# Attention, routing and two MoE layers on one core: exponentials ahead in ScalarE's step, float32 routing factors, later weights held

**Trace summary.** One profiled execution on the slowest core, in us unless ns is written; L12 is line 12 of the kernel. 1 busy time (PEld: TensorE's weight loads), 2 busy tenths in 40 slices (PEclk: granted clock), 3 DMA queues, 4 the chain that ended last, 5 costly groups with the idle time before them and its releaser, 6 DMA issues.

```text
span 511.0 us, 13409 instructions
## 1 busy us (share of the span) xinstructions
PE 444.4 (87%) x5251; PEld 362.4 (71%) x5251; DVE 289.6 (57%) x776; ACT 233.0 (46%) x584; POOL 105.9 (21%) x171
## 2 busy tenths in 40 slices
PE   4899984567777867787899999999999999999996
PEld 3677773455666656576688788888888888888884
DVE  5789775611111111136798887666666766666664
ACT  7688782021222222245566654454445445445443
POOL 6777760533222332334000000000000000000000
PEclk9899998789999999899999999999999999999999
DMA  9998898799562069765000000040000002000002
GB/s 248 258 253 261 254 369 286 286 395 361 223 256 109 21 251 337 251 231 191 0 1 1 1 0 2 0 164 1 0 2 0 1 0 84 0 0 2 0 1 82
DMA packets 31773, 66.25 MB, mean 130 GB/s; under 512 B 4208, under 2 KB 14704, under 8 KB 31728
## 3 DMA queue, kind: packets, MB, share of 16 engines
q1 hardware_dynamic: 29008, 61.30, 35.0%
q0 software_dynamic: 1472, 3.02, 1.7%
q10 hardware_dynamic: 1248, 1.31, 0.8%
HBM read 57.69 MB, written 7.93 MB: 128 GB/s over the span
## 4 chain that ended last, share of the span: by engine, by line
PE 49%; DVE 3%; DMA 1%; ACT 1%; issue 1%; SPq 0%; ACTq 0%; DVEq 0%; POOLq 0%
PE bank L1262 16%; PE bank L1264 16%; PE bank L1263 16%; PE bank L1377 1%; DMA x_tile<-x_rows 1%; DVE reduced L1087 1%; DVE reduced L1090 1%; DMA x_rows<-y_out,rows_to_store 1%; ACT h_copy L730 1%; DVE reduced L1093 0%; ACT turns L727 0%; DVE x2T L1071 0%; DVE gT_lo L1102 0%; DVE wout_lo L1057 0%; ACT turns L734 0%
## 5 line engine op out<-in xcount | busy, mean ns | idle before, releaser
L1262 PE MATMUL bank<-wout_hi,gT_hi 128*128 128x512 f32 x192 | 75.2, 392 | 3.4 <-DVE gT_lo L1102 2.9
L1262 PE MATMUL bank<-x2T,win_hi 128*128 128x512 f32 x192 | 75.6, 394 | 1.6 <-DVE x2T L1071 1.6
L1264 PE MATMUL bank<-x2T,win_lo 128*128 128x512 f32 x192 | 74.8, 390 | 0.0
L1264 PE MATMUL bank<-wout_hi,gT_lo 128*128 128x512 f32 x192 | 74.8, 390 | 0.0
L1263 PE MATMUL bank<-x2T,win_hi 128*128 128x512 f32 x192 | 74.8, 389 | 0.0
L1263 PE MATMUL bank<-wout_lo,gT_hi 128*128 128x512 f32 x192 | 74.8, 389 | 0.0
L734 ACT ACTIVATE turns<-reduced,half_pi 128x512 f32<-128x512 f32 x48 | 34.8, 724 | 71.8 <-DVE reduced L1093 71.8
L727 ACT ACTIVATE turns<-bank,quarter 128x512 f32<-128x512 f32 x48 | 33.0, 688 | 62.0 <-PE bank L1264 62.0
L1019 DVE SCALAR_TENSOR_TENSOR y_out<-bank,gate_of_slot,x_kept 128x128 f32 x18 | 6.3, 351 | 91.9 <-PE bank L1332 91.9
L1083 DVE TENSOR_SCALAR turns<-turns 128x512 f32<-128x512 f32 x48 | 20.5, 426 | 56.1 <-ACT turns L727 56.1
L1332 PE MATMUL bank<-w_slot,hidden_T 128*32 128x128 f32 x1152 | 43.7, 279 | 9.7 <-ACT hidden_T L669 7.5
(11 more groups left out here) (175 smaller groups left out, 752.2 us busy)
## 6 DMA issues: line engine op xcount, KB each, us to landing
w_slot<-weights SPq DMA_DIRECT2D x80, 512.0 KB, 6.5
k_padded<-k_T SPq DMA_DIRECT2D x8, 384.0 KB, 5.0
v_window<-v_pairs SPq DMA_DIRECT2D x8, 384.0 KB, 4.4
out<-out_stage SPq DMA_DIRECT2D x12, 256.0 KB, 2.1
q_heads<-q_T SPq DMA_DIRECT2D x7, 384.0 KB, 7.2
x_tile<-x_rows SPq DMA_DIRECT2D x10, 256.0 KB
x_rows<-x_tok SPq DMA_DIRECT2D x1, 1536.0 KB, 8.5
v_window<-v_pairs SPq DMA_DIRECT2D x16, 88.0 KB, 4.9
```

The source lines that it names most:

```text
L1262: te.matmul(out_ap, a[0], b[0], start=start, stop=False)
L1264: return te.matmul(out_ap, a[1], b[0], start=False, stop=stop)
```

**Starting point.**

- median of 3 runs: 511.08 us (509.24 to 512.89)
- profiled execution: 512.77 us, span 511.0 us
- busy share of the span: TensorE 87%, VectorE 57%, ScalarE 46%, GpSimd 21%
- first and last normalising of attention start (L517): 10.70 us, 76.21 us
- exponentials of one step (L602): four, 0.38 us each
- block sums (L1216), merge (L1223), one pair of heads: 0.86 us, 0.40 us
- ScalarE's waits for the probability transposes (view of waits, to 84 us): 17.2 us, 18 times
- row numbers done (L977): 94.59 us

**Reference program.**

```python
# 1. block-sparse attention: q, k, v of (2, 8, 768, 64); block 32, window 16
k_sum, v_sum = max of k, mean of v over blocks of 32 keys              # 24 summaries a head
scores = [where(|i - j| < 16, q k^T / 8, -1e9), q k_sum^T / 8 + log 32]
a = exp(scores - max); a = a / (sum(a) + 1e-9)
x = a @ [v, v_sum]                                                     # then x is (1536, 512)
# 2. experts: 8 of 512 -> 1024 -> 512, the best one for each token with x @ w_skip > 0
e_idx = argmax(x @ w_gate); gate = softmax(x @ w_gate)[e_idx]
x = x + gate * (relu(x @ w1[e_idx]) @ w2[e_idx])                       # skipped tokens keep x
# 3. dense layer of 512 -> 2048 -> 512
h = x @ w_in; out = (h * cos(h)) @ w_out
```

**Modification.** There are four probability buffers in place of three, and ScalarE's step begins with its exponentials and copies the transposed probabilities of three steps before after them. The first queries are loaded by SyncE's queue, and the zero rows are stored later. In routing the token numbers (tile and partition in one factor) and the gates are float32 in one part, where they were bfloat16 in two and three parts; the making of the token factors is divided between GpSimd and ScalarE by halves of the tokens; the one-hot matrix is float32. The first tile's transposes are issued ahead of the gate products. The loads of expert 3's weights (and those behind them) wait for two gathered tiles in place of one.

```diff
--- before.py
+++ after.py
...
@@ -128,7 +127,7 @@
         kpad = [at(f"k_padded{s}", a + 24 * KB + 3328 * s, [P, S + QT]) for s in range(3)]
         keys = [at(f"keys{s}", a + 34 * KB + 6 * KB * s, [P, TPP, COLS]) for s in range(2)]
         nsc = [at(f"neg_scores{s}", a + (54 + 2 * s) * KB, [P, GT, COLS]) for s in range(2)]
-        prob = [at(f"prob{s}", a + (58 + 2 * s) * KB, [P, GT, COLS]) for s in range(3)]
+        prob = [at(f"prob{s}", a + p * KB, [P, GT, COLS]) for s, p in enumerate((58, 60, 62, 9))]
         probT = [at(f"probT{s}", a + (64 + 2 * s) * KB, [P, GT, 2 * QT]) for s in range(2)]
         xT = at("xT", b, [P, PAIRS, S])
         nbias = at("neg_bias", b + 24 * KB, [P, 3, COLS])
@@ -163,14 +162,12 @@
         prod = at("products", o + 1984, [P, NT, E])
         bprod = at("base_products", o + 2368, [P, E + 1, E])
         intile = at("in_tile", b + 8 * KB, [P, NT, TCOL])
-        tileval = at("tile_values", b + 11 * KB, [P, NT, 2, TCOL], BF16)
+        tileval = at("tile_values", b + 11 * KB, [P, NT, TCOL])
         padrow = at("pad_row", b + 14 * KB, [P, 2, TCOL])
         rowf = at("row_of_slot_f", b + 14 * KB + 512, [P, 2, TCOL])
-        gtile = at("gate_tile_values", b + 15 * KB, [P, NT, GPARTS, TCOL], BF16)
+        gtile = at("gate_tile_values", b + 15 * KB, [P, NT, TCOL])
         zeros = at("zeros", o + 7072, [P, DM])
-        gparts = at("gate_parts", b + 27 * KB + 512, [P, NT, GPARTS], BF16)
-        grest = at("gate_rest", b + 27 * KB + 640, [P, NT])
-        slot1h = at("slot_one_hot", o + 4000, [P, NT, P], BF16)
+        slot1h = at("slot_one_hot", b + 19 * KB, [P, NT, P])
         xg = at("x_sorted", b, [P, CG, P])
...
@@ -339,9 +337,6 @@
             load_k(2)
             load_q(2)
             load_windows(1)
-            sp.wait_ge(zeros_ready, 1)
-            sp.dma_start(xd[NTOK:NTOK + P, :], zeros[:, :]).then_inc(zero_stored, 16)
-            sp.dma_start(xd[NTOK + P:NTOK + ZROWS, :], zeros[0:MT, :]).then_inc(zero_stored, 16)
             with nc.allow_non_contiguous_dma("small gate weights"):
                 sp.dma_start(identw[:, :, P:P + E], w_gate.rearrange("(c p) e -> p c e", p=P)).then_inc(wg_loaded, 16)
                 sp.dma_start(identw[:, :, P + E:P + E + 1], w_skip.rearrange("(c p o) -> p c o", p=P, o=1))\
@@ -360,6 +355,10 @@
                     sp.wait_ge(xps_ready, GPP * i)
                 if i + 2 < PAIRS:
                     load_windows(i + 2)
+                if i == 1:
+                    sp.wait_ge(zeros_ready, 1)
+                    sp.dma_start(xd[NTOK:NTOK + P, :], zeros[:, :]).then_inc(zero_stored, 16)
+                    sp.dma_start(xd[NTOK + P:NTOK + ZROWS, :], zeros[0:MT, :]).then_inc(zero_stored, 16)
                 if i == PPB + 1:
                     store_x(GPP * PPB, 0, TPB, 0, PPB)
             store_x(GPP * (PAIRS - 1), TPB, NT, 0, PPB - 1)
@@ -368,7 +367,8 @@
             sp.wait_ge(xps_ready, STEPS)
             for e in (2, 3, 4):
                 if e == 3:
-                    sp.wait_ge(tiles_ready, 1)
+
+                    sp.wait_ge(tiles_ready, 2)
                 if e == 4:
                     sp.wait_ge(x_stored, 16 * XSTORES)
                 for c in range(NCH):
...
@@ -511,23 +511,23 @@
                     chain(g.memset(quarter[:, :], 0.25))
                     g.memset(halfpi[:, :], float(np.pi / 2)).then_inc(consts_ready, 1)
 
-            def normalise(s, par, p3):
+            def normalise(s, par, p4):
                 pool.wait_ge(rinv_ready, s + 1)
-                pr = prob[p3][:, :, :]
+                pr = prob[p4][:, :, :]
                 g.tensor_tensor(pr, pr, rinv[:, par, :].rearrange("p (t o) -> p t o", o=1)
                                 .broadcast_to([P, GT, COLS]), ALU.mult).then_inc(p_ready, 1)
 
             for s in range(STEPS):
                 if s + GPP < STEPS:
                     make_keys(s + GPP)
-                normalise(s, s % 2, s % 3)
+                normalise(s, s % 2, s % 4)
                 if s < 3:
                     attention_constants(s)
                 routing_constants(s)
 
             pool.wait_ge(intile_ready, 1)
-            g.tensor_tensor(tileval[:, :, 1, :], intile[:, :, :], tnext[:, :].rearrange("p (n o) -> p n o", o=1)
-                            .broadcast_to([P, NT, TCOL]), ALU.mult).then_inc(tileval_pool, 1)
+            g.tensor_tensor(tileval[:, 0:TPB, :], intile[:, 0:TPB, :], tnext[:, 0:TPB].rearrange("p (n o) -> p n o", o=1)
+                            .broadcast_to([P, TPB, TCOL]), ALU.mult).then_inc(tileval_pool, 1)
 
 
             xq = xd.rearrange("r (g f) -> (r g) f", g=CG)
@@ -593,13 +593,13 @@
         def _(act):
             sc = nc.scalar
 
-            def exps(s, par, p3):
+            def exps(s, par, p4):
 
                 act.wait_ge(nmin_ready, s + 1)
-                ge(act, pt_ready, s - 2)
+                ge(act, pt_ready, s - 3)
                 ge(act, rinv_ready, s - 1)
                 for t in range(GT):
-                    last = sc.activation(prob[p3][:, t, :], nsc[par][:, t, :], ACT.Exp, bias=nmin[:, par, t:t + 1],
+                    last = sc.activation(prob[p4][:, t, :], nsc[par][:, t, :], ACT.Exp, bias=nmin[:, par, t:t + 1],
                                          scale=-1.0, accum_out=dsum[:, par, t:t + 1])
                 last.then_inc(exp_done, 1)
 
@@ -622,16 +622,15 @@
                     act.dma_start(xd[P * t:P * (t + 2), P * (PPB - 1):].rearrange("(t p) f -> p t f", p=P),
                                   x_tok[:, t:t + 2, P * (PPB - 1):]).then_inc(x_stored, 16)
 
-            act.dma_start(qt[0][:, :], qT[0, :, :]).then_inc(q_loaded[0], 16)
 
             act.wait_ge(pads_ready, 1)
             for s in range(3):
                 sc.activation(vwin[s][0:NSUM, 1:TPP - 1, :], vwin[s][0:NSUM, 0:1, :].broadcast_to([NSUM, TPP - 2, 2 * D]),
                               ACT.Copy).then_inc(sums_zeroed, 1)
             for s in range(STEPS):
+                exps(s, s % 2, s % 4)
                 if s >= 3:
                     copy_probT(s - 3, (s - 3) % 2)
-                exps(s, s % 2, s % 3)
                 if s >= 5:
                     copy_xtok(s - 5)
             for s in range(STEPS - 3, STEPS):
@@ -669,7 +668,9 @@
                 sc.activation(hT[:, j, :], ht_ps[j][:, 0:P], ACT.Copy).then_inc(ht_ready[j], 1)
 
             act.wait_ge(intile_ready, 1)
-            sc.activation(tileval[:, :, 0, :], intile[:, :, :], ACT.Copy, scale=pcol[:, :]).then_inc(tileval_act, 1)
+            for t in range(TPB, NT):
+                last = sc.activation(tileval[:, t, :], intile[:, t, :], ACT.Copy, scale=tnext[:, t:t + 1])
+            last.then_inc(tileval_act, 1)
             act.wait_ge(base_ready, 1)
             ntiles = act.value_load(base[0:1, E:E + 1], min_val=E, max_val=MAXT)
             act.wait_ge(x_stored, 16 * XSTORES)
@@ -987,25 +988,13 @@
             v.memset(lists[:, TCOL:ICOL, :], 0)
             v.tensor_copy(lists[:, 0:TCOL, 1:2].rearrange("p k o -> p (k o)"), idx_read[:, AHEAD:AHEAD + TCOL]).then_inc(lists_ready, 1)
 
+
             dve.wait_ge(gate_ready, 1)
-            rest = gate
-            for part in range(GPARTS):
-                now = gparts[:, :, part:part + 1].rearrange("p t o -> p (t o)")
-                v.tensor_copy(now, rest[:, :]).then_inc(gparts_ready, 1)
-                if part + 1 < GPARTS:
-                    dve.wait_ge(gparts_ready, part + 1)
-                    then(v.tensor_tensor(grest[:, :], rest[:, :], now, ALU.subtract))
-                    rest = grest
-            dve.wait_ge(gparts_ready, GPARTS)
-            GP = [P, NT, GPARTS, TCOL]
-            v.tensor_tensor(gtile[:, :, :, :], gparts[:, :, :].rearrange("p t (g o) -> p t g o", o=1).broadcast_to(GP),
-                            intile[:, :, :].rearrange("p t (o k) -> p t o k", o=1).broadcast_to(GP), ALU.mult)\
-                .then_inc(gtile_ready, 1)
+            v.tensor_tensor(gtile[:, :, :], intile[:, :, :], spread(gate[:, :], TILE), ALU.mult).then_inc(gtile_ready, 1)
             keep_x(0)
+            dve.wait_ge(gate_summed, 1)
+            v.tensor_copy(gate4[:, :], gate_ps[:, 0:TCOL]).then_inc(gate4_ready, 1)
             keep_x(1)
-            dve.wait_ge(gate_summed, 1)
-            v.tensor_reduce(out=gate4[:, :], in_=gate_ps[:, 0:GPARTS * TCOL].rearrange("p (g k) -> p k g", g=GPARTS),
-                            axis=AX.X, op=ALU.add).then_inc(gate4_ready, 1)
             then(v.tensor_scalar(basef[:, E + 1:E + 2], basef[:, E:E + 1], 1.0 / CG, 0.5 - 0.5 / CG, ALU.mult, ALU.add))
             then(v.tensor_scalar(basef[:, E + 1:E + 2], basef[:, E + 1:E + 2], MAGIC, -MAGIC, ALU.add, ALU.add))
             v.tensor_copy(base[:, E + 1:E + 2], basef[:, E + 1:E + 2]).then_inc(base_ready, 1)
...
@@ -1271,15 +1260,11 @@
 
             pe.wait_ge(base_ready, 1)
             first = [0] + [pe.value_load(base[0:1, e:e + 1], min_val=e, max_val=THR - 1 + e) for e in range(1, LOADS)]
```

(29 more changed lines are left out.)

**After the run.** Change in run time: +2.3%.

The changed kernel takes 523.44 us (median of 10 runs, 520.18 to 534.14) against 510.75 (508.88 to 513.68): ratio 1.0232, 95% interval 1.0188 to 1.0277, so it is slower by 12.7 us.

A forecast was written before the change was run, and what follows sets the result against it. In attention no engine idles long; a loop over two steps through ScalarE's exponentials and copy was to set about 3.1 us a step. 511.1 + 5 (attention) - 1.5 (routing and first tiles) = 514.5 us, range 506 to 521.

The forecast's parts named there:

- Attention, +5 us: Attention: the new order closes a loop over two steps, about 3.1 us a step against 2.85, so +5 us.
- The plain loop: Attention: scores, minimum, exponentials, copy, values to next-but-one scores, with signalling 5.75 us, before block sums and merge.
- about 0.5 us is lost: Routing: float32 index products are longer, but the first gather waits for stored rows instead, so about 0.5 us is lost.
- Start of the tiles, -1 to -2 us: Routing with first token tiles: earlier transposes and second tile against longer gate and index products, together -1 to -2 us.
- The last stage is untouched: After the token tiles: the last stage does not change, no term in the sum.

**Why the prediction was wrong.**

The forecast was 514.5 us, range 506 to 521; 523.44 us were measured, where the kernel before takes 510.75.

The main cause of the slowdown is twofold. ScalarE's new order, exponentials ahead of the copy, closes a loop over two steps of attention: from the fifth interval on a step takes 3.12 us in place of 2.85, 5.1 us over these nineteen steps. The float32 routing costs about 5.8 us: 3.0 until the index sums are there, and 2.8 just before the dense layer. The first was forecast. The steps that failed concern the second: the prediction let the float32 index products cost 0.5 us, because it took the first gather to wait for stored rows, and it let the way to the dense layer cost nothing.

1. *Attention, +5 us: right, with some luck in the sum.* The prediction said that with the copy behind the exponentials, the chain scores, minimum, exponentials, copy, values, scores of two steps later would set the pace at 3.1 us a step against 2.85. From the fifth interval on it is 3.12 us in all six kernels with the new order, 2.83 with the order alone undone in the changed kernel, and 2.84 with the copy halfway through the exponentials. Routing began 5.6 us later in the changed kernel's profile and 3.3 to 6.5 us later in the others with the new order; that scatter comes from the first four intervals. The loop was priced by two errors that nearly cancel. The plain loop was put at 5.75 us, of which 0.2 was signalling that no run shows; in the changed kernel it took 5.47 (scores at 48.42 and 53.89), which alone would be 2.74 us a step and no brake. The block sums (0.86) and the merge (0.40) come once in three steps, so they weigh 0.84 us on a loop of two, where the prediction added 0.4. 5.47 + 0.84 is 6.31 us, near the measured 6.23 for two steps; 5.75 + 0.84 would have given 3.3 us a step.

2. *Index products, "about 0.5 us is lost": wrong, this is the step that failed first.* The prediction gave the float32 index products no duration at all. It leant on 0.9 us between the row numbers and the first gather, which it read as a wait for stored rows, as the profile names it. There was no such slack. The gather starts 0.87 to 0.88 us after the row numbers in all nine profiles, so it follows them to 0.01 us. Before, with the end of the row numbers at 94.59:

```profile
94.34 0.25 DVE L977 TENSOR_SCALAR row_to_read_of_slot<-row_of_slot_f,column_group 128x56 int32<-128x56 f32 x1
...
95.47 1.23 POOL L537 DMA_INDIRECT x_sorted<-x_rows,row_to_read_of_slot  x1 [3.62 <-DMA x_rows<-x_tok]
```

and with bfloat16 routing put back in the changed kernel, where the same wait is put down to the row numbers:

```profile
97.99 0.25 DVE L979 TENSOR_SCALAR row_to_read_of_slot<-row_of_slot_f,column_group 128x56 int32<-128x56 f32 x1
...
99.12 1.23 POOL L540 DMA_INDIRECT x_sorted<-x_rows,row_to_read_of_slot  x1 [3.62 <-DVE row_to_read_of_slot L979]
```

So what the index products lose, the gather loses in full. Twelve float32 products are 24 passes of 0.22 us, 5.34 us together, where 24 bfloat16 passes took 1.46 us, in two groups with a wait for the one-hot matrix between them. The sums are there 3.0 us later after the start of routing, in all four kernels with float32 (12.97 to 13.13 against 9.94 to 9.98), and the first gather is 3.0 us later too. The prediction had the price in sight: it gave the twelve float32 gate products 2 to 3 us, and the index products are twelve of the same shape. They cost more than the gate products (3.30 us) because the granted clock was 0.50 all through them (97.00 to 102.36 us), the lower level of 1.2 GHz, and 0.85 during the gate products. It was 0.50 during the bfloat16 ones too (91.08 to 93.74 us before). The Trainium skill, "TensorE: Matmul & The Clock Gate", in the section on weight-path performance modes, says that weights of 128 columns are loaded by a fast path unless they are float32; the trace agrees, with 0.87 us for 18 bfloat16 weight loads (48 ns each) against 5.19 for 24 float32 ones (216 ns each).

3. *Start of the tiles, -1 to -2 us: the number came out, its cause is not shown.* The prediction expected a net gain of 1 to 2 us from the first tile's transposes ahead of the gate products and from a second tile that lands 1 to 2 us earlier, because the loads of expert 3's weights are held until two tiles are gathered. From the index sums to the first output it is 15.04 us against 16.12, 1.1 less, and the second tile was copied at 108.80, 4.0 us ahead of its use by TensorE, where before it was 0.4 us. From the start of the first gather to that copy it is 4.71 us against 7.76 before, but 4.65 with the hold undone in the changed kernel, so the earlier landing is there without the hold. And this stretch differs by more than 1.1 us between kernels with the same code in it: 15.04, 15.12 and 18.04 us with float32 routing and the hold for two tiles, 16.12 and 19.49 with bfloat16 routing and the old hold. Part of the scatter is TensorE's clock. The float32 gate products, put at 2 to 3 us, took 3.02, 3.30, 3.83 and 5.37 us in the four kernels with them, at granted clocks of 0.93, 0.85, 0.73 and 0.50; the last is the kernel with the copy halfway through the exponentials, the 18.04. With the hold for two tiles undone the stretch is 16.38.

4. *"The last stage is untouched": true of the dense layer (273.3 us both), false for the way to it, the second step that failed.* From the last tile's output to the first dense product it is 12.47 us before and 15.27 after. No product or wait there was changed. The chain that ended last, before:

```profile
226.86 3.33 DMA x_rows<-y_out,rows_to_store
230.49 0.33 SPq L378
```

and after:

```profile
241.33 5.01 DMA x_rows<-y_out,rows_to_store
246.65 3.24 DMA x_tile<-x_rows
250.02 2.75 PE bank L1361 x12
```

The transposes of the tokens, before and after:

```profile
233.68 1.06 PE L1377 MATMUL bank<-ident,x_tile 128*128 128x128 f32 x8 [1.28 <-DMA x_tile<-x_rows]
235.08 1.09 PE L1377 MATMUL bank<-ident,x_tile 128*128 128x128 f32 x8 [0.33 <-DMA x_tile<-x_rows]
```

```profile
250.02 3.58 PE L1361 MATMUL bank<-ident,x_tile 128*128 128x128 f32 x16 [3.15 <-DMA x_tile<-x_rows]
```

The same store of the last tile takes 5.01 us instead of 3.33, which is 1.7 us of the 2.8. TensorE, which waited 3.15 us for the tokens (1.28 before), then makes its 16 passes of transposes at a granted clock of 0.52, where it was 1.00 before, and from the first of them to the first dense product it takes 0.9 us longer (5.00 against 4.06). The remaining 0.2 us lie between the store and the transposes.

In the 4 us behind the store's issue the five kernels with the longer stretch have one instruction packet (16 KB, as 30 packets of that queue make 0.49 MB) and 30 or 31 software packets, the four others none and 32 or 33. Twelve idle bfloat16 products added to TensorE's program, with routing as before, brought a stretch of 15.59 us and the packet; five more ScalarE instructions did not (12.43 us). So a longer program of TensorE is enough to bring the packet and the delay, by one execution with one added length. That the packet is a block of TensorE's own program is inferred from this. That it holds up a few packets of the store on one DMA engine is only read from the counts: 2.1% of 16 engines over 4 us is 1.3 us of one. The Trainium skill, "DMA: Bandwidth & Descriptors", section on queues, rings and completion order, says that each DMA engine drains a whole packet of one queue before it turns to the next; that would fit, but no run here shows it. The page "Runtime: NRT & Kernel Launch" of the Trainium skill, section on instruction fetch, calls the cost of a block's boundary mostly hidden; where the packet falls behind this store, the stretch is 2.4 to 3.2 us longer (15.00 to 15.61 against 12.43 to 12.59).

5. *What stays open.* The 18 tiles took 114.3 to 119.9 us in the other kernels and 122.3 in the profile of the change, of which one tile alone 10.85 us (7.47 before) with TensorE idle in it on "issue" (waiting for nothing that the profile shows) while the DMA queues were full:

```profile
210.89 0.73 PE L1298 MATMUL bank<-w_slot,xT_tile 128*32 128x128 f32 x17 [3.39 <-issue]
...
217.18 0.63 PE L1317 MATMUL bank<-w_slot,hidden_T 128*32 128x128 f32 x11 [1.98 <-issue]
```

Adding the terms read from the profiles, 5.6 + 3.0 - 1.1 + 2.8 is 10.3 us of the 12.7 measured; the rest was not isolated. In the prediction's own terms: attention 5 forecast and 5.6 found, routing with the start of the tiles -1.5 and +1.9, the way to the dense layer 0 and 2.8. The timed ratios agree in direction only. With float32 routing undone the ratio to the kernel before falls from 1.0232 to 1.0133, about 5 us. With the order undone it falls to 1.019, about 2 us, and with the copy halfway to 1.0199, though attention was 5 us shorter in both; the order alone in the kernel before gives 1.0123, about 6 us. Each has an interval of about 1% to either side, so the split rests on the stages in the profiles, not on them.

**What to carry to other kernels.**

Before moving an operation ahead on an engine in a software pipeline, write down the loop that it closes, and divide it by the number of steps that it spans; work that comes once in several steps is weighed by the steps of the loop, too. Work filled into a wait pays only if the operation pushed behind it has slack. Before counting on slack behind a wait, check in a second profile whether the waiting instruction keeps its distance to the other thing that it needs: a constant distance means that the other thing sets it. Give every product whose type changes its own duration from a row of the same shape, at the clock of its place in the kernel. A change in an engine's instruction count can move time in a stage that no line of it touches; compare stage by stage to the end, and test it by adding idle instructions.

**What the runs showed of the hardware that was not expected.**

A float32 product of 128x128 by 56 columns cost 0.44 us (two passes of 0.22) at a granted clock of 0.50, where a bfloat16 one cost 0.06 at the same clock; in the gate products it cost 0.28 (3.30 / 12) at 0.85 and 0.45 (5.37 / 12) at 0.50. The first indirect gather started 0.87 to 0.88 us after the end of the instruction that made its row numbers, in nine profiles of nine. One instruction packet of 16 KB, while a 64 KB indirect store was under way, went with a landing 1.4 to 2.1 us later (4.69 to 5.38 us against 3.24 to 3.33), and, with TensorE at its lower clock behind it, with 2.4 to 3.2 us in all.
